# Windowed attention ahead of a mixture of experts: global probabilities of a tile turned and weighed as one block

### Which function is being tuned?

```python
k_all = np.concatenate([k_g, k_l], axis=2)
v_all = np.concatenate([v_g, v_l], axis=2)
out_g = np.matmul(sm(scale * np.matmul(q_g, k_all.transpose(0, 1, 3, 2))), v_all)
s_ll = scale * np.matmul(q_l, k_l.transpose(0, 1, 3, 2))
mask = np.abs(pos[:, None] - pos[None, :]) <= 32
s_ll = np.where(mask, s_ll, -1000000000.0)
s_lg = scale * np.matmul(q_l, k_g.transpose(0, 1, 3, 2))
out_l = np.matmul(sm(np.concatenate([s_lg, s_ll], axis=-1)), v_all)
```

### What was edited?

A head's exponentials no longer overwrite the scores: ScalarE writes them in two pieces to a second tile, `pr`, with the local parts of the four query tiles first (512 columns) and the four global parts behind them (128 columns). The global part is turned in one transpose of 128 rows in place of two of 64, copied in one piece of 128 columns, and multiplied in one matmul by a block-diagonal tile of global values, 128 rows x 260 columns, in place of two matmuls of 64 rows x 130. That tile is cleared once, and four small DMAs a load put its blocks in place of one. Score and maximum tiles have two buffers in place of four, and the mask of a head waits for the exponentials of the head two before it. At the start, fewer idle matmuls run ahead of the first scores, the wait for the constants comes later, and unit 0 is turned ahead of the scores of unit 4.

```diff
-        vg = [place("vg0", [2 * SG, 4, 2, D + 1], F32)]
+        vg = [place("vg0", [P, 4, 4, D + 1], F32)]
...
-        sc = [place(f"sc{n}", [P, 640], F32) for n in range(4)]
-        eT = [place(f"eT{n}", [P, 768], F32) for n in range(2)]
+        sc = [place(f"sc{n}", [P, 640], F32) for n in range(2)]
+        pr = [place(f"pr{n}", [P, 640], F32) for n in range(2)]
+        eT = [place(f"eT{n}", [P, 640], F32) for n in range(2)]
...
-                sp.dma_start(vg[qd][:].rearrange("p h j d -> p (h j d)"), vg_t[i - 1, qd]).then_inc(v_loaded[qd], 16)
+                for j in range(4):
+                    sp.dma_start(vg[qd][SG * j:SG * j + SG, :, j, :], vg_t[i - 1, qd]).then_inc(v_loaded[qd], 16)
...
+            sp.wait_ge(zeros_ready, 2)
             values(1, 0)
...
+            def wake_for_scores(i, u, a):
+
+                wait_scores(i, u)
+                pe.matmul(cols(7, 32), a[:, 0:P], a[:, 0:32], start=True, stop=True)
+
             pe.wait_ge(zeros_ready, 1)
-            stay_awake(4, 6, eT[0])
-            pe.wait_ge(memsets_done, 1)
-            pe.wait_ge(const_loaded, 16)
+            stay_awake(2, 6, eT[0])
...
-                    for b in range(2):
-                        mm = pe.transpose(cols(5, P, odd + P * b)[0:2 * SG, :], e[:, 320 * b + P:320 * b + P + 2 * SG], ident)
-                    mm.then_inc(gprobsT_ready, 1)
-                    first = [160 * j + SG * (j % 2) for j in range(4)]
+                    pe.transpose(cols(5, P, odd), e[:, 512:640], ident).then_inc(gprobsT_ready, 1)
                 for c in range(1, 4):
-                    mm = pe.transpose(cols(4, P, P * c), e[:, first[c]:first[c] + P], ident)
+                    mm = pe.transpose(cols(4, P, P * c), e[:, P * c:P * c + P], ident)
...
-                    for b in range(2):
-                        pe.matmul(cols(6 + k % 2, 2 * (D + 1), 2 * (D + 1) * b), et[0:2 * SG, 512 + P * b:512 + P * b + P],
-                                  vg[qd][0:2 * SG, h].rearrange("p j d -> p (j d)"), start=(b == 0), stop=False,
-                                  skip_group_check=True)
+                    pe.matmul(cols(6 + k % 2, 4 * (D + 1)), et[:, 512:640], vg[qd][:, h].rearrange("p j d -> p (j d)"),
+                              start=True, stop=False, skip_group_check=True)
...
-            for u in (0, 2, 4):
-                wait_scores(1, u)
-                stay_awake(1, 7, eT[0])
-                scores(u)
+            wake_for_scores(1, 0, eT[0])
+            scores(0)
+            stay_awake(2, 6, eT[0])
+            wake_for_scores(1, 2, eT[0])
+            scores(2)
+            pe.wait_ge(const_loaded, 16)
             turn_probs(1, 0)
+            wake_for_scores(1, 4, cst)
+            scores(4)
...
                     act.wait_ge(lowered_ready, lowered(i, k))
-                    nc.scalar.activation(e[:], e[:], ACT.Exp, scale=SCALE).then_inc(exp_ready, 1)
+                    act.wait_ge(probsT_ready, U * i + k - 1)
+                    low = sc[head_of(k)[1]]
+                    local = bass.AP(tensor=low[:].tensor, offset=low[:].offset, ap=[low[:].ap[0], [320, 2], [192, 2], [1, P]])
+                    both = low[:].rearrange("p (b n) -> p b n", b=2)[:, :, P:P + 2 * SG]
+                    nc.scalar.activation(e[:, 0:512].rearrange("p (b a n) -> p b a n", b=2, a=2), local, ACT.Exp, scale=SCALE)
+                    nc.scalar.activation(e[:, 512:640].rearrange("p (b n) -> p b n", b=2), both, ACT.Exp, scale=SCALE
+                                         ).then_inc(exp_ready, 1)
...
-                r, n = (SG, P) if k in GQ else (2 * SG, 2 * P)
-                nc.scalar.copy(eT[k % 2][0:r, 512:512 + n], cols(5, n, 256 * (k % 2))[0:r, :]).then_inc(gprobsT_copied, 1)
+                r = SG if k in GQ else P
+                nc.scalar.copy(eT[k % 2][0:r, 512:640], cols(5, P, P * (k % 2))[0:r, :]).then_inc(gprobsT_copied, 1)
...
-            nc.vector.memset(eT[1][:, 512:768], 0.0)
+            nc.vector.memset(eT[1][:, 512:640], 0.0)
+            nc.vector.memset(vg[0][:], 0.0)
+            nc.vector.memset(vg[1][:], 0.0).then_inc(zeros_ready, 1)
...
-                    dve.wait_ge(probsT_ready, U * i + (unit_of(h - 4) if h >= 4 else unit_of(h + 4) - U) + 1)
+                    dve.wait_ge(exp_ready, U * i + (unit_of(h - 2) if h >= 2 else unit_of(h + 6) - U) + 1)
```

More of the change, by code:

```diff
@@ L108, in program @@
         vv = [place("vv0", [P, 4, 9, D + 1], F32)]
-        vg = [place("vg0", [2 * SG, 4, 2, D + 1], F32)]
+        vg = [place("vg0", [P, 4, 4, D + 1], F32)]
         early = at[0]
         vv.append(place("vv1", [P, 4, 9, D + 1], F32))
-        vg.append(place("vg1", [2 * SG, 4, 2, D + 1], F32))
+        vg.append(place("vg1", [P, 4, 4, D + 1], F32))
         ve = [v[:, :, 0:5] for v in vv]
         vo = [v[:, :, 5:9] for v in vv]
-        sc = [place(f"sc{n}", [P, 640], F32) for n in range(4)]
-        eT = [place(f"eT{n}", [P, 768], F32) for n in range(2)]
+        sc = [place(f"sc{n}", [P, 640], F32) for n in range(2)]
+        pr = [place(f"pr{n}", [P, 640], F32) for n in range(2)]
+        eT = [place(f"eT{n}", [P, 640], F32) for n in range(2)]
         scg = place("scg", [P, SL + SG], F32)
-        mx = [place(f"mx{n}", [P, 4], F32) for n in range(4)]
+        mx = [place(f"mx{n}", [P, 4], F32) for n in range(2)]
         gmx = place("gmx", [P, 2], F32)
@@ L269, in probs_of @@
         def probs_of(k):
-            return scg if k in GQ else sc[head_of(k)[2] % 4]
+            return scg if k in GQ else pr[k % 2]
         def lowered(i, k):
@@ L430, in lower @@
             def lower(i, k):
-                e, m = probs_of(k), mx[head_of(k)[2] % 4]
+                e, m = sc[head_of(k)[1]], mx[head_of(k)[1]]
                 pool.wait_ge(max_ready, NH * i + head_of(k)[2] + 1)
@@ L540, in turn_probs @@
                 e = probs_of(k)
-                odd = 256 * (k % 2)
+                odd = P * (k % 2)
                 pe.wait_ge(exp_ready, U * i + k + 1)
@@ L546, in turn_probs @@
                     pe.transpose(cols(5, P, odd)[0:SG, :], e[:, 512:544], ident).then_inc(gprobsT_ready, 1)
-                    first = [P * c for c in range(4)]
                 else:
-                    for b in range(2):
-                        mm = pe.transpose(cols(5, P, odd + P * b)[0:2 * SG, :], e[:, 320 * b + P:320 * b + P + 2 * SG], ident)
-                    mm.then_inc(gprobsT_ready, 1)
-                    first = [160 * j + SG * (j % 2) for j in range(4)]
+                    pe.transpose(cols(5, P, odd), e[:, 512:640], ident).then_inc(gprobsT_ready, 1)
                 for c in range(1, 4):
-                    mm = pe.transpose(cols(4, P, P * c), e[:, first[c]:first[c] + P], ident)
+                    mm = pe.transpose(cols(4, P, P * c), e[:, P * c:P * c + P], ident)
                 mm.then_inc(probsT_ready, 1)
@@ L560, in weigh @@
                 pe.wait_ge(x_ready, U * i + k - 1)
-                pe.wait_ge(v_loaded[qd], 32 * i)
+                pe.wait_ge(v_loaded[qd], 80 * i)
                 if k in GQ:
@@ L1042, in maxima @@
                 else:
-                    dve.wait_ge(probsT_ready, U * i + (unit_of(h - 4) if h >= 4 else unit_of(h + 4) - U) + 1)
+                    dve.wait_ge(exp_ready, U * i + (unit_of(h - 2) if h >= 2 else unit_of(h + 6) - U) + 1)
                     bank = scores_ps(k)
-                    nc.vector.tensor_tensor(probs_of(k)[:].rearrange("p (b n) -> p b n", b=2),
+                    nc.vector.tensor_tensor(sc[h % 2][:].rearrange("p (b n) -> p b n", b=2),
                                             ps[:, bank:bank + 2, 0:320],
@@ L1050, in maxima @@
                     dve.wait_ge(masked_ready, U * i + k + 1)
-                    nc.vector.tensor_reduce(mx[h % 4][:], probs_of(k)[:].rearrange("p (j n) -> p j n", j=4),
+                    nc.vector.tensor_reduce(mx[h % 2][:], sc[h % 2][:].rearrange("p (j n) -> p j n", j=4),
                                             AX.X, ALU.max).then_inc(max_ready, 1)
@@ L1308, in attention_layout @@
     v_t = np.stack(tiles, axis=2).reshape(NB, 2, 4, 9, P, D + 1).transpose(0, 1, 4, 2, 3, 5).reshape(NB, 2, P, -1)
[L1309 to L1312, removed]
+    vg_t = with_one(v_g).reshape(NB, 2, 4, SG, D + 1).transpose(0, 1, 3, 2, 4)
     qg_t = head_dims_first(q_g).transpose(0, 2, 1, 3)
```

### Where does the old version spend its time?

The page is one execution under the profiler, slowest core; times in us unless marked ns, Lnnn a source line. Parts: engine busy times, 40 slices in busy tenths (PEclk is TensorE's granted clock), DMA queues, the critical chain, the costliest instruction groups (busy, mean ns, idle before and its releaser), DMA issues.

```text
span 357.0 us, 8036 instructions
## 1 busy us (share of the span) xinstructions
PE 334.4 (94%) x3081; PEld 238.1 (67%) x3081; DVE 205.7 (58%) x424; ACT 136.0 (38%) x260; POOL 77.9 (22%) x88
## 2 busy tenths in 40 slices
PE   7599999999999999889988999999999999999991
PEld 3357877877877777323433258888888888888880
DVE  1448878788788355601140487566565656566660
ACT  1136556556556532110120555534324232432430
POOL 0224564554554300000000576600000000000000
PEclk9789999999999999999989899999999999999997
DMA  7994998988999994889999900003001100300202
GB/s 261 331 324 137 386 300 292 380 295 298 389 286 397 419 409 195 285 300 426 369 404 390 386 29 0 1 0 120 0 0 66 53 0 2 118 0 2 89 4 62
DMA packets 18452, 73.22 MB, mean 205 GB/s; under 512 B 2740, under 2 KB 3700, under 8 KB 14708
## 3 DMA queue, kind: packets, MB, share of 16 engines
q1 hardware_dynamic: 17380, 72.31, 54.7%
q0 software_dynamic: 896, 0.23, 0.3%
q10 hardware_dynamic: 144, 0.26, 0.2%
HBM read 68.08 MB, written 4.46 MB: 203 GB/s over the span
## 4 chain that ended last, share of the span: by engine, by line
PE 89%; DVE 5%; issue 3%; ACT 1%; DVEq 0%; ACTq 0%
PE ps L797 16%; PE ps L794 16%; PE ps L534 6%; PE ps L576 6%; PE ps L585 6%; PE ps L741 4%; PE ps L494 4%; PE ps L771 4%; PE ps L712 4%; PE ps L554 4%; PE ps L544 3%; PE ps L525 3%; PE ps L631 2%; PE ps L550 2%; PE ps L569 2%
## 5 line engine op out<-in xcount | busy, mean ns | idle before, releaser
L797 PE MATMUL ps<-wlo,gg 128*128 128x512 f32 x204 | 80.5, 395 | 0.0
L794 PE MATMUL ps<-whi,gg 128*128 128x512 f32 x204 | 80.2, 393 | 0.0
L1197 DVE SCALAR_TENSOR_TENSOR nt<-uu,ps 128x512 f32<-128x512 f32 (+2 forms) x80 | 48.5, 608 | 49.5 <-ACT uu L950 48.4
L950 ACT ACTIVATE uu<-ps 128x512 f32<-128x512 f32 (+2 forms) x80 | 42.8, 537 | 84.8 <-PE ps L771 81.2
L435 POOL TENSOR_TENSOR sc<-sc,mx 128x640 f32<-128x640 f32 x32 | 40.1, 1253 | 63.8 <-DVE mx L1051 63.8
L1208 DVE TENSOR_TENSOR gg<-nt,ps 128x512 fp32r<-128x512 f32 (+2 forms) x80 | 47.9, 600 | 0.1
L794 PEld LDWEIGHTS ps<-whi,gg 128*128 128x128 f32 x204 | 38.4, 188 | 8.8
L797 PEld LDWEIGHTS ps<-wlo,gg 128*128 128x128 f32 x204 | 38.3, 188 | 8.0
L1046 DVE TENSOR_TENSOR sc<-ps,cst 128x640 f32<-128x640 f32 x32 | 26.2, 820 | 14.3 <-PE ps L534 13.9
L872 ACT COPY eT<-ps 64x256 f32<-64x256 f32 (+1 forms) x40 | 13.8, 344 | 46.1 <-PE ps L550 33.2
L771 PE MATMUL ps<-cT,Pst 128*128 128x512 f32 (+2 forms) x80 | 29.0, 366 | 0.6 <-DVE gg L1208 0.5
(11 more groups left out here) (115 smaller groups left out, 427.9 us busy)
## 6 DMA issues: line engine op xcount, KB each, us to landing
ring<-moe_w SPq DMA_DIRECT2D x6, 2048.0 KB, 10.1
kT<-k_t SPq DMA_DIRECT2D x16, 640.0 KB, 6.9
w<-moe_w SPq DMA_DIRECT2D x5, 2048.0 KB, 9.8
w<-moe_w SPq DMA_DIRECT2D x10, 1024.0 KB, 9.6
vv<-v_t SPq DMA_DIRECT2D x8, 1170.0 KB, 7.5
qT<-q_t SPq DMA_DIRECT2D x16, 256.0 KB, 5.0
win<-moe_w_in SPq DMA_DIRECT2D x4, 1024.0 KB, 17.2
wout<-moe_w_out SPq DMA_DIRECT2D x4, 1024.0 KB, 14.2
```

What stands on the lines that cost most here:

```text
L794: pe.matmul(o, g, hi, start=(c == 0), stop=False)
L797: mm = pe.matmul(o, g, lo, start=False, stop=(c == NC - 1))
L950: nc.scalar.activation(uu[c % 2][:, 0:width], cols(h_bank(i, c), width), ACT.Square, scale=(1.0 / 3) ** 0.5).then_inc(square_ready, 1)
L1197: nc.vector.scalar_tensor_tensor(out=nt[c % 2][:, 0:width], in0=uu[c % 2][:, 0:width], scalar=1.0, in1=cols(h_bank(i, c), width), op0=ALU. ...
```

### How long did it take before?

| | before |
|---|---|
| time, median of 3 runs | 359.11 us (356.85 to 359.18) |
| the profiled execution: its time, its span | 358.8 us, 357.0 us |
| busy over the span: TensorE / VectorE / ScalarE / GpSimd | 94% / 58% / 38% / 22% |
| TensorE's share of the chain that ended last | 89% |
| attention, 24 to 98 us: TensorE busy | 100%, granted clock 1.00 |
| attention, 24 to 98 us: VectorE, ScalarE, GpSimd busy | 59.0, 42.9, 36.8 of 74 us |
| start, 13 to 24 us: TensorE busy, granted clock | 8.91 of 11 us, 0.69 |
| loads, 0 to 24 us | 302 GB/s |

### Did it help?

Change in run time: -3.0%.

The changed kernel takes 347.24 us (median of 4 runs, 345.24 to 348.66), beside 358.51 us before (4 runs): a ratio of 0.970, 95% interval 0.965 to 0.976, which is 10.6 us of 358.5 (the medians lie 11.3 us apart). On another chip, where three further kernels were compared with it, the ratio was 0.976 (0.970 to 0.982), or about 8.6 us. The prediction was 350.4 us, 8.7 us under the 359.1 us that it started from.

A forecast was written before the change was run, and what follows sets the result against it. The prediction took TensorE to bound attention: 359.1 us, less 6.7 for cheaper heads, less 3 for the start, plus 1 for costs, makes 350.4 us. The range was 345 to 356.5 us, with chance 0.76 for faster by over 1%.

The forecast's parts named there:

- the main mechanism: Attention stage: TensorE is busy without a gap, VectorE at about 80%, so what leaves TensorE leaves the time; 6.7 us.
- The price of a head: TensorE's slot in attention: one transpose and two weight loads saved for each of 32 heads, together 6.7 us.
- The transpose: Attention: one of two 64-row transposes, 0.11 us each, goes in each of 32 heads; 3.5 us.
- two weight loads saved: Global matmul in attention: 0.05 us for each load saved, 0.64 to 0.54 us; 3.2 us over the heads.
- The start: Ahead of the attention loop: fewer idle matmuls and the turn moved ahead bring the steady slots some 3 us earlier.
- unit 0 being turned earlier: At the start: unit 0's turn moved ahead, part of the some 3 us expected with fewer idle matmuls.
- The limit named, the loads: At the start: loads, at 302 GB/s, keep the gain from being more than some 3 us.
- The 1 us of costs: Attention: exponential in two pieces, the mask's wait and small DMAs together add 1 us.
- The exponential in two pieces: ScalarE in attention: adds perhaps 0.15 us to an engine that has slack; part of 1 us of costs.
- The mask's wait on the exponential two heads back: Attention: that exponential ends before VectorE gets to the mask in the trace; part of 1 us of costs.
- The way to the other side: Attention: a two-buffer loop holds back each of 32 heads by 0.4 us, adding 13 us, to 363 us; slower: chance 0.08.
- Behind attention nothing changed: After attention: nothing changes, since expert weights are asked for relative to attention's end; no time counted.

### Why was the prediction right?

**The direction and the main mechanism held.** The forecast said that in attention TensorE is the bound, so that a transpose and half of the weight loads taken from each of 32 heads leave the time. The kernel went from 358.5 to 347.2 us (ratio 0.970, 0.965 to 0.976), 10.6 us less by the ratio and about 8 us where runs of both kernels met the same granted clock; 8.7 us were forecast. The main cause is less work on TensorE for each head and an earlier start. The stretch from one row of global scores to the next (a half batch: four heads and one unit of global queries) fell from 13.26 to 12.39 us, and the first scores ran at 6.1 in place of 9.3 us. With the new start alone the ratio was 0.987 (4.8 us less, 3 to 4 at one clock), with the new slots alone 0.989 (3.8 us less, about 5 at one clock). That the sum came so near is in part luck, since two of its terms were off in opposite directions.

**The price of a head was mis-sized, 0.21 for 0.31 us, and for a wrong reason.** The transpose was right, 0.11 us. The forecast gave the other 0.10 us to two weight loads saved. With the global matmul split again in two of 130 columns, both with 128 rows of weights, the piece takes 0.55 in place of 0.54 us: the loads were worth nothing. One matmul of the same 260 columns with 64 rows starts 0.10 us later behind the transposes and holds the next matmuls 0.09 us longer. What was saved, 0.2 us a head, is the cost of a 64-row matmul between matmuls of 128 rows. The forecast saw the cost at one side, and took it for something else.

**The forecast had no term for VectorE, and that cancelled the first error.** It called VectorE, about 80% busy, free. At 0.31 us for each of four heads a half batch should take 12.02 us; it took 12.39, because TensorE waited once in it (0.95 in place of 0.62 us for one row of matmuls) for a mask. That mask ends a chain on VectorE, of mask, maxima, division and mask, which starts only when TensorE's scores are there. When the mask was moved ahead of the division, the wait moved to another slot and the half batch stayed at 12.39. When one small VectorE instruction a unit was left out, of which one stood in that chain, it fell to 12.14. So of 1.24 us a half batch, 0.87 was kept, or 0.22 a head, close to the 0.21 of the forecast by accident. Of the last 0.12 us the place is known and the remedy is not: with the instruction left out, the same row of matmuls still took 0.78 in place of 0.62 us. Whether VectorE's load as a whole (86% busy) or the length of this chain is the limit was not separated.

**The start came out at 3 to 5 us, for 3 forecast.** The new start alone gave 4.8 us by the ratio (3.5 to 6.2) and 3 to 4 us at one clock. The forecast gave part of it to unit 0 being turned earlier. With that turn put back behind the scores of unit 4 and all else of the new start kept, the kernel took 347.2 beside 347.1 us: the turn's place is worth nothing. The gain is in fewer idle matmuls and in asking for the constants later, taken together; the constants landed at 8.1 us, so neither would have brought the first scores to 6.1 us alone. The limit named, the loads, is real: TensorE then waits 2.3 us for the third pair's queries, with the loads at 340 GB/s between 13 and 24 us.

**The 1 us of costs was of the right order, and its parts were not.** The exponential in two pieces (0.63 + 0.29 us, overlapping, for 0.74) cost nothing that shows. The mask's wait on the exponential two heads back is not in the changed kernel's list of waits. The four small DMAs for one load of values take about 3 us of the queue where one took 0.5, and TensorE waited for those values 0.6 us in one profile; in a second profile it waited 0.9 us for them and 1.2 us more where the profile names no releaser. The kernel before had no such wait.

**The way to the other side,** a loop of mask, maxima, subtraction and exponential over two buffers that would hold each head by 0.4 us, was not there. The wait it spoke of was seen only when the mask was moved forward, as 0.2 us once in a half batch.

**Behind attention nothing changed,** as forecast. The profiled spans differ there by 1.3 us (229.4 and 228.1 us), since the kernel before ran 16 matmuls at a lower clock (3.22 for 1.92 us). The changed kernel did so too in its second profile (3.03 us).

### What carries over to other kernels?

Price a change on the busiest engine from the starts of its neighbours, at both sides: what a 64-row matmul between 128-row ones costs stood partly in the gap in front of it. Then ask what the second busiest engine leaves of the gain, by its chains and not only by its busy share: with VectorE at 81% before, a half batch that TensorE alone would have done 9% faster kept 70% of that saving, and the rest went to one chain of four VectorE steps between two scores. Compare times at one granted clock before a difference is put down to a change: here 2 to 3 of 10.6 us were the clock. And where the loads are at 0.97 of their share, leave the order of the queue alone unless each load's deadline is worked out: moving 2 MB from ahead of the next keys to behind the next values, which were late, made the queries late and cost 10 us.

### What did the runs show of the hardware?

- A matmul with 64 rows of weights between ones with 128 cost about 0.1 us at each side (0.42 for 0.32 us, 0.63 for 0.54). Two fp32 matmuls of 130 columns with 128 rows took 0.55 us, one of 260 took 0.54.
- TensorE's clock after a wait differs from run to run. Behind a wait of 3.8 us the granted clock was 0.50 for 3 us and a row of 32 score matmuls took 2.41 us in place of 1.32. Behind the wait of 2.3 us at the start it was 0.84 between 13 and 24 us in one profile of the changed kernel, and 1.00 in another with the same wait.
- Four DMAs of 32 partitions, in pieces of 260 bytes, kept the issuing queue busy for about 3 us (2.5 to 3.2), two of 64 partitions in pieces of 520 bytes for 1.2 to 1.9, where one of 64 partitions took 0.5. After and then before, in the timeline of the queue:

```profile
33.51 3.18 SPq L317 DMA_DIRECT2D vg<-vg_t  x4
```

```profile
49.32 0.48 SPq L315 DMA_DIRECT2D vg<-vg_t  x1
```

- The same start, with the same code, met different clocks: between 13 and 24 us the granted clock was 0.84 in the changed kernel's first profile and 1.00 in its second, and the first global scores of the loop stood at 30.03 and 28.51 us. Attention ended at 117.24 and 117.32 us all the same, since the second one waited 0.9 and 1.2 us at the starts of two batches, the first one 0.6 us at one. An early gain of a microsecond says little about the end when the loads are this close to their limit.
